# Attention with the scores formed once, by queries, and the probabilities transposed on TensorE

### What is the reference?

```python
def _attn_ref(q, k, v, mem_k, mem_v):          # q, k, v: (4, 8, 768, 64); 8 memory keys
    chunk, left_ctx, right_ctx = (32, 16, 8)
    scale = 1.0 / np.sqrt(D)
    for c in range(S // chunk):
        ...
        k_full = np.concatenate([mem_k, k[:, :, l_start:r_end]], axis=2)
        v_full = np.concatenate([mem_v, v[:, :, l_start:r_end]], axis=2)
        scores = scale * np.matmul(q_c, k_full.transpose(0, 1, 3, 2))
        scores = scores - np.max(scores, axis=-1, keepdims=True)
        a = np.exp(scores)
        a = a / (np.sum(a, axis=-1, keepdims=True) + 1e-09)
        out[:, :, c_start:c_end] = np.matmul(a, v_full)
```

### Which lines change?

The scores by keys, the shift and the bf16 maxima go. The scores are formed once, by queries. VectorE multiplies them by the scale and adds a mask read from SBUF, into `masked`, and takes the maximum of that; ScalarE takes the exponential of each head with its maximum as the bias, a scalar for each row, since the maximum now lies on the same partition as the scores; TensorE transposes the probabilities of each head, and ScalarE copies them to `pT`. Blocks now go through VectorE and ScalarE in halves of four heads. `masked`, `probs` and `pT` have one buffer for each half. The selectors in bf16, `aug` and their loads are replaced by one load of the mask, and twelve products of zeros instead of six fill TensorE's second step.

```diff
-FILL = {-1: 6, 0: 6}
+FILL = {-1: 12, 0: 6}
...
-    sel = sba("sel", [P, KINDS, HEADS, KEYS], BF16)
-    small = sba("small", [P, 2 * QB], BF16)
-    aug = sba("aug", [P, 2, QB], BF16)
+    mask = sba("mask", [QB, KINDS, KEYS])
+    masked = sba("masked", [QB, 2, HH, KEYS])
+    probs = sba("probs", [QB, 2, HH, KEYS])
...
-    pT = sba("pT", [KEYS, 2, HEADS, QB])
+    pT = sba("pT", [KEYS, 2, HH, QB])
...  SyncE
-        sp.dma_start(small[:, :], small_bits.bitcast(BF16)).then_inc(small_in_a, 16)
-        sp.wait_ge(sel_zero, 1)
-        sp.dma_start(sel[0:AUG, :, :, :].rearrange("p w h k -> p (w h k)"), sel_bits.bitcast(BF16)).then_inc(sel_in, 16)
+        sp.dma_start(mask[:, :, :], mask_rows).then_inc(mask_in, 16)
...  ScalarE
-        def exps(n):
-            if n >= 2:
-                act.wait_ge(pv_done, n - 1)
-            for half in range(2):
-                act.wait_ge(st_done, 2 * n + half + 1)
-                nc.scalar.activation(pT[:, n % 2, half * HH:(half + 1) * HH, :], ps[:, PST0 + half, 0:HH * QB], ACT.Exp,
-                                     scale=float(DH) ** -0.5).then_inc(exp_done, 1)
+        def exps(n, half):
+            act.wait_ge(max_done, 2 * n + half + 1)
+            if n >= 1:
+                act.wait_ge(pT_done, 2 * n + half - 1)
+            for i in range(HH):
+                at = half * HH + i
+                last = nc.scalar.activation(probs[:, half, i, :], masked[:, half, i, :], ACT.Exp, bias=negmax[:, n % 2, at:at + 1])
+            last.then_inc(exp_done, 1)
+
+        def pT_evac(n):
+            if n >= 1:
+                act.wait_ge(pv_done, n)
+            for half in range(2):
+                act.wait_ge(pT_done, 2 * n + half + 1)
+                nc.scalar.activation(pT[:, half, :, :], ps[:, PPT0 + half, 0:HH * QB], ACT.Copy).then_inc(pT_out, 1)
...
-        for n in range(-1, NB):
+        for n in range(-2, NB):
             if is_block(n + 1):
-                nmT_evac(n + 1)
-                exps(n + 1)
+                exps(n + 1, 1)
+                pT_evac(n + 1)
             if is_block(n):
                 xTg_evac(n)
+            if is_block(n + 2):
+                exps(n + 2, 0)
...  VectorE
+        def maxima(n, half):
+            dve.wait_ge(s_done, 2 * n + half + 1)
+            if n == 0:
+                dve.wait_ge(mask_in, 16)
             if n >= 1:
-                dve.wait_ge(nmT_done, n)
-            V.tensor_copy(nm[:, 0, :], negmax[:, :]).then_inc(nm_done, 1)
-            dve.wait_ge(nm_done, 2 * n + 1)
-            V.tensor_tensor(nm[:, 1, :], negmax[:, :], nm[:, 0, :], ALU.subtract).then_inc(nm_done, 1)
+                dve.wait_ge(exp_done, 2 * n + half - 1)
+            V.scalar_tensor_tensor(masked[:, half, :, :], ps[0:QB, PS0 + half, :].rearrange("p (h k) -> p h k", h=HH),
+                                   float(DH) ** -0.5, mask[:, kind_of(n):kind_of(n) + 1, :].to_broadcast([QB, HH, KEYS]),
+                                   ALU.mult, ALU.add).then_inc(mask_added, 1)
+            dve.wait_ge(mask_added, 2 * n + half + 1)
+            V.tensor_reduce(negmax[:, n % 2, half * HH:(half + 1) * HH], masked[:, half, :, :], AX.X, ALU.max,
+                            negate=True).then_inc(max_done, 1)
...
         for n in range(-2, NB):
+            if is_block(n + 1):
+                maxima(n + 1, 1)
             if is_block(n):
                 normalise(n)
             if is_block(n + 2):
-                maxima(n + 2)
+                maxima(n + 2, 0)
...  TensorE
         def scores(n):
             pe.wait_ge(qk_inn[n % QK_SLOTS], 16 * (n // QK_SLOTS) + 16)
+            if n >= 1:
+                pe.wait_ge(mask_added, 2 * n)
             for i in range(HEADS):
-                ins = mm(ps[0:QB, PS0 + i % 2, (i // 2) * KEYS:(i // 2 + 1) * KEYS], qT(n, i), kT(n, i),
-                         start=False, stop=True, skip_group_check=True)
+                ins = mm(ps[0:QB, PS0 + i % 2, (i // 2) * KEYS:(i // 2 + 1) * KEYS], qT(n, i), kT(n, i), start=True, stop=True)
...
-        def shift_scores_T(n):
-            pe.wait_ge(nmT_out, n + 1)
+        def p_transposes(n):
             for half in range(2):
+                pe.wait_ge(exp_done, 2 * n + half + 1)
+                if n >= 1:
+                    pe.wait_ge(pT_out, 2 * n + half - 1)
                 for i in range(HH):
-                    last = mm(ps[:, PST0 + half, i * QB:(i + 1) * QB], sel[:, kind_of(n), half * HH + i, :], aug[:, n % 2, :],
-                              start=False, stop=True, skip_group_check=True)
-                last.then_inc(st_done, 1)
+                    last = T(ps[:, PPT0 + half, i * QB:(i + 1) * QB], probs[:, half, i, :], ident[0:QB, 0:QB])
+                last.then_inc(pT_done, 1)
...
             if is_block(n):
                 pv(n)
+            if is_block(n + 2):
+                scores(n + 2)
+            if n == -1:
+                pe.wait_ge(ident_in, 16)
             if is_block(n + 1):
-                negmax_T(n + 1)
-            if is_block(n + 2):
-                mask_to_scores(n + 2)
-                scores(n + 2)
-            if is_block(n + 1):
-                scores_T(n + 1)
-                shift_scores_T(n + 1)
+                p_transposes(n + 1)
             if is_block(n):
                 x_transposes(n)
             if is_block(n - 1):
                 gate_products(n - 1)
```

More of the change, by code:

```diff
@@ L57 @@
 WARM_UP = 16
-FILL = {-1: 6, 0: 6}
+FILL = {-1: 12, 0: 6}
 QK_SLOTS, V_SLOTS, X_SLOTS = 4, 4, 4
 KINDS = 3
-AUG = 2 * HEADS + CPB
 WARM_ROWS = (28, 7)
@@ L115, in constants, with masks @@
     return c
[L118 to L127, removed]
+def masks():
+    m = np.full((QB, KINDS, KEYS), NEG, np.float32)
+    m[:, :, :NMEM] = 0
     for kind, j in enumerate((0, 1, BPS - 1)):
@@ L132, in selectors @@
             lo, hi = max(0, first - LEFT), min(SEQ, first + CHUNK + RIGHT)
[L133 to L139, removed]
+            m[c * CHUNK:(c + 1) * CHUNK, kind, NMEM + lo - w:NMEM + hi - w] = 0
+    return m
 def attention_moe_rational(nc, qk, v, modality_id, w_gate, modality_bias, w1, w2, w_in, w_out, a, b,
-                           consts, sel_bits, small_bits, out):
+                           consts, mask_rows, out):
     ctx = ExitStack()
@@ L182, in attention_moe_rational @@
     v_in = sba("v_in", [KEYS, V_SLOTS, HEADS, VW])
-    negmax = sba("negmax", [QB, HEADS])
-    nm = sba("nm", [QB, 2, HEADS], BF16)
+    negmax = sba("negmax", [QB, 2, HEADS])
     rden = sba("rden", [QB, 2, HEADS])
-    pT = sba("pT", [KEYS, 2, HEADS, QB])
+    pT = sba("pT", [KEYS, 2, HH, QB])
     x_sb = sba("x_sb", [QB, X_SLOTS, D])
@@ L327, in attention_moe_rational @@
     consts_in, ident_in, wg_in, small_in = sem("consts_in"), sem("ident_in"), sem("wg_in"), sem("small_in")
-    sel_zero, sel_in, small_in_a, aug_set, warm_up_set = (sem("sel_zero"), sem("sel_in"), sem("small_in_a"), sem("aug_set"),
-                                                          sem("warm_up_set"))
+    mask_in, warm_up_set = sem("mask_in"), sem("warm_up_set")
     qk_inn = [sem(f"qk_in{s}") for s in range(QK_SLOTS)]
@@ L333, in attention_moe_rational @@
     x_stored = [sem(f"x_stored{s}") for s in range(X_SLOTS)]
-    s_done, negmax_done, nm_done, nmT_done, nmT_out = sem("s_done"), sem("negmax_done"), sem("nm_done"), sem("nmT_done"), sem("nmT_out")
-    st_done, exp_done, pv_done, den_step, x_done = sem("st_done"), sem("exp_done"), sem("pv_done"), sem("den_step"), sem("x_done")
+    s_done, mask_added, max_done, exp_done = sem("s_done"), sem("mask_added"), sem("max_done"), sem("exp_done")
+    pT_done, pT_out, pv_done, den_step, x_done = sem("pT_done"), sem("pT_out"), sem("pv_done"), sem("den_step"), sem("x_done")
     xTg_done, xTg_out, gate_done = sem("xTg_done"), sem("xTg_out"), sem("gate_done")
@@ L433, in settle @@
         engine.sem_inc(event_passed, 1)
-    PS0, PST0, PV0, PX, PL = 0, 2, 4, 6, 7
-    NMT = slice(NB * E, NB * E + QB)
+    PS0, PPT0, PV0, PX, PL = 0, 2, 4, 6, 7
     CX, CH, CHT, CY = 0, 1, 3, 5
@@ L450, in load_qk @@
             if n >= QK_SLOTS:
-                sp.wait_ge(st_done, 2 * (n - QK_SLOTS) + 2)
+                sp.wait_ge(s_done, 2 * (n - QK_SLOTS) + 2)
             sp.dma_start(qk_in[:, n % QK_SLOTS, :], qk[n, :, :]).then_inc(qk_inn[n % QK_SLOTS], 16)
@@ L597, in load_win @@
             pool.dma_start(win_raw[:, s, :], win_v[:, c, piece * WPIECE:(piece + 1) * WPIECE]).then_inc(win_in[s], 16)
-        nc.gpsimd.memset(sel[:, :, :, :], 0.0).then_inc(sel_zero, 1)
         load_win(0, 0)
@@ L886, in _ @@
         V.memset(warm_up[:, :], 0.0).then_inc(warm_up_set, 1)
[L888 to L892, removed]
-            for half in range(2):
[L895 to L898, removed]
-            if n >= 1:
-                dve.wait_ge(nmT_done, n)
-            V.tensor_copy(nm[:, 0, :], negmax[:, :]).then_inc(nm_done, 1)
-            dve.wait_ge(nm_done, 2 * n + 1)
```

(16 more changed lines are left out.)

### What does the profiler show before the change?

The page is one execution under the profiler, slowest core; times in us unless marked ns, Lnnn a source line. Parts: engine busy times, 40 slices in busy tenths (PEclk is TensorE's granted clock), DMA queues, the critical chain, the costliest instruction groups (busy, mean ns, idle before and its releaser), DMA issues.

```text
span 1118.7 us, 19688 instructions
## 1 busy us (share of the span) xinstructions
PE 1061.4 (95%) x6382; PEld 880.2 (79%) x6384; DVE 705.1 (63%) x1146; ACT 523.6 (47%) x890; POOL 177.6 (16%) x202
## 2 busy tenths in 40 slices
PE   7999998249999999999988999999999999999998
PEld 4888887138888888888777888888888888888886
DVE  2454545874525122212229998888988888988986
ACT  1222222223433222222227667666667666766664
POOL 3122120561222221212133520000000000000000
PEclk9999999579999999999999999999999999999999
DMA  5676663427151111111240001001001000100101
GB/s 175 178 234 189 198 178 94 155 67 257 43 196 38 46 38 46 38 47 39 94 162 29 11 1 62 14 0 56 19 0 47 28 0 0 56 0 0 38 1 38
DMA packets 38783, 81.38 MB, mean 73 GB/s; under 512 B 8511, under 2 KB 9151, under 8 KB 38740
## 3 DMA queue, kind: packets, MB, share of 16 engines
q1 hardware_dynamic: 33476, 64.54, 18.0%
q0 software_dynamic: 5264, 16.26, 4.8%
HBM read 62.69 MB, written 19.40 MB: 73 GB/s over the span
## 4 chain that ended last, share of the span: by engine, by line
PE 90%; DVE 6%; DMA 2%; issue 1%; ACT 0%; POOL 0%; SPq 0%; DVEq 0%; POOLq 0%
PE ps L1494 8%; PE ps L1496 7%; PE ps L1495 7%; PE ps L1482 7%; PE ps L1481 7%; PE ps L1480 7%; PE ps L1407 4%; PE ps L1409 4%; PE ps L1408 4%; PE ps L1386 4%; PE ps L1388 4%; PE ps L1387 4%; PE ps L1291 4%; PE ps L1257 3%; PE ps L1265 2%; PE ps L1396 2%
## 5 line engine op out<-in xcount | busy, mean ns | idle before, releaser
L1494 PE MATMUL ps<-wout_hi,gT_hi 128*128 128x512 f32 x384 | 151.5, 394 | 2.1 <-DVE gT_lo L1172 2.1
L1496 PE MATMUL ps<-wout_hi,gT_lo 128*128 128x512 f32 x384 | 149.7, 390 | 0.0
L1495 PE MATMUL ps<-wout_lo,gT_hi 128*128 128x512 f32 x384 | 149.5, 389 | 0.0
L821 ACT ACTIVATE den<-ps 128x512 f32<-128x512 f32 x96 | 57.4, 598 | 158.9 <-PE ps L1482 158.9
L1480 PE MATMUL ps<-x2T_hi,win_hi 128*128 (+1 forms) x336 | 130.9, 390 | 0.9 <-DVE num L1151 0.9
L1482 PE MATMUL ps<-x2T_hi,win_lo 128*128 (+1 forms) x336 | 130.8, 389 | 0.0
L1481 PE MATMUL ps<-x2T_lo,win_hi 128*128 (+1 forms) x336 | 130.7, 389 | 0.0
L1145 DVE TENSOR_TENSOR num<-num,ps 128x512 f32<-128x512 f32 x96 | 65.8, 686 | 44.2 <-ACT num L822 44.0
L1045 DVE TENSOR_TENSOR xT_lo<-ps,xT_hi 128x512 fp32r<-128x512 f32 x27 | 18.7, 691 | 117.3 <-ACT xT_hi L759 117.3
L1407 PE MATMUL ps<-w_hi,hT_hi 128*128 x208 | 86.3, 415 | 1.3 <-DVE y_sb L1058 1.3
L766 ACT ACTIVATE hT_hi<-ps 128x512 fp32r<-128x512 f32 x52 | 30.9, 597 | 117.3 <-PE ps L1396 66.3
(11 more groups left out here) (196 smaller groups left out, 2198.4 us busy)
## 6 DMA issues: line engine op xcount, KB each, us to landing
w_raw<-moe_w SPq DMA_DIRECT2D x32, 512.0 KB, 6.0
qk_in<-qk SPq DMA_DIRECT2D x32, 448.0 KB, 4.2
v_in<-v SPq DMA_DIRECT2D x32, 260.0 KB, 3.2
x_rows<-x_sb SPq DMA_DIRECT2D x32, 192.0 KB, 2.1
out<-out_sb SPq DMA_DIRECT2D x24, 256.0 KB, 2.1
x_raw<-y_rows SPq DMA_DIRECT2D x22, 256.0 KB, 2.6
wout_raw<-moe_w_out SPq DMA_DIRECT2D x4, 1024.0 KB, 7.8
win_raw<-moe_w_in POOLq DMA_DIRECT2D x16, 224.0 KB, 4.1
```

What stands on the lines that cost most here:

```text
L1494: mm(bank, gT_hi[:, gs, tok], wout_hi[:, f, :], start=f == 0, stop=False, skip_group_check=True)
L1495: mm(bank, gT_hi[:, gs, tok], wout_lo[:, f, :], start=False, stop=False, skip_group_check=True)
L1496: last = mm(bank, gT_lo[:, gs, tok], wout_hi[:, f, :], start=False, stop=f == FD - 1, skip_group_check=True)
```

### What were the times without the change?

| | |
|---|---|
| median of 3 runs | 1120.19 us (1119.62 to 1120.77) |
| the profiled execution, and its span | 1120.65 us, 1118.7 us |
| busy: PE, DVE, ACT | 95%, 63%, 47% |
| attention, from the first scores to the last gate products | about 13 to 193 us |
| start of the product L1272, in three blocks that follow each other | 120.69, 126.12, 131.54 us: one block each 5.42 us |
| between 100 and 160 us: PE, DVE, ACT, POOL busy | 60.00, 29.51, 16.45, 12.32 us |
| there: granted clock, DMA share, bytes | 1.00, 0.66, 190 GB/s |
| TensorE's wait before the first mask product, at 12.85 us | 4.77 us, ended by the load of `sel` |

### Did it help?

Faster: a run takes 3.1% less time than it did.

| | before | after |
|---|---|---|
| median | 1119.9 us (4 runs, 1119.6 to 1120.77) | 1085.99 us (4 runs, 1081.41 to 1087.74) |
| ratio | | 0.969, 95% interval 0.9659 to 0.972 |
| span of the profiled execution | 1118.7 us | 1084.5 us |
| first values product (block 0) starts | 21.90 us | 15.93 us |
| last values product (block 31) starts | 188.34 us | 153.14 us |

Of 34.2 us in the span, 6.0 were won ahead of the first values product and 29.2 between the first and the last; 1.0 was lost behind.

What follows compares the result with a forecast made beforehand. TensorE's work was taken to set the attention stage's pace, with VectorE and ScalarE close. At 4.25 us a block 31 steps save 36 us, the start 4 more: 1120.2 - 40 = 1080 us, range 1073 to 1095.

Steps and rivals of the forecast that it cites:

- TensorE's load of a block: Attention stage: 2.02 us of products leave and 0.70 us of transposes come, so 5.42 us a block becomes 4.10.
- VectorE, forecast 3.7 us of work: Attention stage, each block: two 96x512 passes at about 0.69 us come, 0.33 us goes; about 4.0 us with gaps.
- ScalarE, forecast 3.5 us: Attention stage, each block: eight exponentials 2.0 us, two evacuations of 0.49, one of x at 0.5; near 3.9 with wait.
- The ring over the engines: Attention stage: from one block's values product round to the next but one's, about 7 us for two blocks; shouldn't bind.
- Transfers from 190 to 245 GB/s: Attention stage: transfers must rise from about 190 to 245 GB/s, at a busy share near 0.9.
- The start, forecast 4 us better: Kernel start: the 4.8 us selector wait goes, the path to the first values product lengthens; 4 us gained.
- The rest only moves earlier: The rest of the kernel: claimed only to move earlier, with no gain or loss of its own counted.
- The route to a slower end: Attention stage: single-buffer waits on mask pass, exponentials and transposes line up at 5.7 us a block, about 1127 us; slower 0.03.

### Why was the prediction nearly right, and which step missed?

The kernel became 3.1% faster, 1085.99 us where 1080 was forecast within 1073 to 1095.

The main cause is TensorE's shorter work in a block of the attention stage: it was the engine that never waited there, before and after, and its block went from 5.42 to 4.20 us. With VectorE's and ScalarE's work untouched and only the scores by keys left out of the kernel before, a block took 4.56 us and the time was 1096.38; with TensorE's transposes of the probabilities made twice in the new kernel (its four small loads of constants moved to a later place) a block took 4.86 us instead of 4.20, and the time rose from 1078.3 to 1096.37; with VectorE's maxima left out it stayed at 4.20. ScalarE's work in a block rose from about 1.5 to 3.5 us and VectorE's from about 2.7 to 3.6, and this cost nothing, because both still fit under 4.20 us.

Point by point:

- **TensorE's load of a block, forecast 4.10 us, was 4.20.** Mis-sized was what the scores by keys and the shift were worth: 1.32 us in the timeline, but about 0.10 of it stayed, behind the scores by queries (1.05 us to the next product instead of 0.95); the likely reason is a pause at the end of a group of products that read 64 partitions. The eight transposes took 0.71 us, as forecast from four transposes of the attention output.
- **VectorE, forecast 3.7 us of work, about 4.0 with gaps.** It had 34.3 us in 40, which is 3.60 a block, and 0.44 us of waiting for TensorE. The two passes took 0.69 and 0.68 us each, as forecast.
- **ScalarE, forecast 3.5 us, near 3.9 with its wait.** It had 33.7 in 40, 3.54 a block, with 0.63 us of waiting. That the sum came out is partly luck. Eight exponentials took 2.44 us, not 2.0 (and eight of the forecast's own 0.27 us are 2.16): one of 96x128 lasts 0.395 us, and the next starts 0.29 us behind the start of the one before, (2.44 - 0.395) / 7. The two copies of the probabilities took 0.87 together, not 0.98, and the pieces overlap at their ends: 2.44, 0.87 and 0.50 add up to 3.81, and the engine was busy for 3.54. The Trainium skill, page "VectorE: DVE Perf Modes", section "The TRN2 errata — SBUF-src ops pay a fixed extra latency per instruction", gives 350 cycles for a ScalarE copy of 128 elements from SBUF; as an estimate at the 1.2 GHz of that page's table that is 0.29 us, and the trace agrees for the step from one start to the next, not for the 0.395 us that one lasts. The two sizes that the forecast went by were of reads from PSUM.
- **The ring over the engines, put at about 7 us for two blocks, would not bind, and a block would take near 4.25 us.** Right: 4.20, with TensorE never waiting; the length of the ring itself was not measured. Without the stall described next, 31 blocks took 129.7 us against 166.4, a gain of 36.8 us where 36 was forecast.
- **Transfers from 190 to 245 GB/s would be carried.** As a mean that held: 239 GB/s, at a share of 0.78 where near 0.9 was forecast. What missed is the step that took it as a mean. SyncE's loads of constants behind block 4, one of them in 3072 pieces of 8 bytes, held its queue for 5.91 us. The kernel before took a hold of 5.05 us without a wait, since the queries and keys of block 9 were still issued 6.9 us ahead of their use; at 4.20 us a block they were issued 2.6 us ahead. TensorE waited 2.90 us, its granted clock fell from 1.00 to 0.50 (2.4 to 1.2 GHz) for about 10 us, and together that cost 7.5 us. With the four small loads moved behind block 28 the kernel took 1078.3 us, with only the large one moved 1078.83. The Trainium skill, page "TensorE: Matmul & The Clock Gate", section "HAM oscillation — how this bites in real kernels", describes a wait for a transfer that lets the clock fall, so that the work behind it starts slow; the trace agrees for the wait of 2.90 us. Waits of 0.79 and 1.61 us in two other kernels left the clock at 1.00, but with the maxima left out it fell behind a wait of 0.62 us, so why it fell here and not there stays open.
- **The start, forecast 4 us better, was 6.0.** The first values product started at 15.93 us instead of 21.90: the first scores started at 9.02 us, right behind the products of zeros, instead of 13.84 us behind the load of the selectors. So the first scores came 4.8 us earlier, the size of the wait for the selectors that went. What missed is that the path from there to the first values product would be longer: it took 6.9 us, at the full clock, where the old one took 8.1, at a granted clock of 0.83 between 10 and 20 us, behind that wait (the first scores lasted 2.03 us instead of 1.12). In the traces of kernels that are the same up to there the first scores started between 8.10 and 9.40 us, so about 1 us of the 6.0 can be chance.
- **The rest only moves earlier.** Nearly: from the last values product to the end it was 930.4 us before and 931.4 after. Over kernels that hardly differ in that part it was 929.3 to 933.8 us, and no cause of that was found; differences of 1 to 4 us in the time of one run say nothing of the change.

The sum in hindsight: 1080, plus 7.5 for the stall, less 2.0 at the start, less 0.8 in the blocks, plus 1.0 behind, is 1085.7. Missed gain and unforeseen gain partly cancelled. That the four runs spread over 6 us (1081.41 to 1087.74) may come from a stall of changing length, or from a clock that does not fall each time; only one of them has a trace, so that stays open.

The route to a slower end, all waits in single buffers lined up one after another at 5.7 us a block, didn't come about (and by the forecast's own terms it would have given 1120.2 + 31 x 0.28 - 4, about 1125, not 1127): halves of four heads let VectorE, ScalarE and TensorE each work on another half, and one buffer for each half was enough.

### What carries over to other kernels?

When one engine never waits, take its work away even if the other engines' loads rise to within half a microsecond of it; price what leaves by the start of the next instruction, and check whether a pause at the end of a group leaves with it or only moves. Then go through everything that had slack under the old pace, above all one-off loads in the queue that feeds the loop: a hold of 5.05 us cost nothing at 5.42 us a block, one of 5.91 us cost 7.5 at 4.20, and moving either the small loads or the large one gave nearly all of it back.

### What did the runs show of the hardware?

- TensorE's clock and short waits: with a wait of 2.90 us amid full work the granted clock fell to 0.50 for about 10 us, and of the 7.5 us lost 2.9 were the wait and 4.6 came behind it, in work at that clock. Behind waits of 0.79 and 1.61 us it stayed at 1.00. Behind a wait of 0.62 us in the last block it stayed at 1.00 in one kernel and fell to 0.50 in the one without the maxima, where the values products then took 2.80 us instead of 1.55.
- Behind a load of 24 KB in pieces of 8 bytes the next issue of the same queue lasted 3.9 us, and 5.9 us (5.05 in the kernel before) with a load of 656 KB ahead of both; most other issues last 0.3 to 0.5 us.
- ScalarE's eight exponentials of 96x128 from SBUF last 0.395 us each but start 0.29 us apart; by the sum of single durations they would be 3.2 us, and they are 2.44.
